# Loading stT one phase earlier than xT, and placing both groups of score matmuls together

**Trace summary.** One profiled execution on the slowest core, in us unless ns is written; L12 is line 12 of the kernel. 1 busy time (PEld: TensorE's weight loads), 2 busy tenths in 40 slices (PEclk: granted clock), 3 DMA queues, 4 the chain that ended last, 5 costly groups with the idle time before them and its releaser, 6 DMA issues.

```text
span 1250.8 us, 16109 instructions
## 1 busy us (share of the span) xinstructions
PE 1235.3 (99%) x5888; PEld 1005.2 (80%) x5888; DVE 666.4 (53%) x1098; ACT 468.1 (37%) x782; POOL 107.0 (9%) x167
## 2 busy tenths in 40 slices
PE   8989999999999999999999999999999999999998
PEld 5767777777878788988888888888888888888887
DVE  5656445465766753465545554446444565445333
ACT  6753434332332321244433433334433343333221
POOL 0000000034455450000000000000000000000000
PEclk9999999999999999999999999999999999999999
DMA  9975353546666531635543154440544504442043
GB/s 313 307 225 170 125 165 110 164 130 199 211 219 197 187 107 68 236 118 168 176 120 126 40 170 119 125 153 1 183 121 126 177 1 151 123 129 69 34 135 118
DMA packets 113702, 181.84 MB, mean 145 GB/s; under 512 B 16097, under 2 KB 42721, under 8 KB 111585
## 3 DMA queue, kind: packets, MB, share of 16 engines
q1 hardware_dynamic: 96032, 163.88, 41.5%
q10 hardware_dynamic: 17600, 17.04, 3.9%
HBM read 129.50 MB, written 51.38 MB: 145 GB/s over the span
## 4 chain that ended last, share of the span: by engine, by line
PE 97%; DMA 1%; DVE 1%; ACT 0%; SPq 0%; issue 0%; ACTq 0%; DVEq 0%
PE acc L1417 30%; PE acc L1306 15%; PE ab L1318 15%; PE ab L1410 14%; PE att L1410 10%; PE acc L1291 3%; PE att L1261 2%; PE ab L1328 2%; PE ab L1507 2%; PE att L1243 1%; PE att L1252 1%; PE att L1225 1%; PE ab L1225 1%; DMA raw_p<-in_w 1%; PE att L1267 0%; DMA stT<-in_state_t 0%
## 5 line engine op out<-in xcount | busy, mean ns | idle before, releaser
L1417 PE MATMUL acc<-wbig,mid 128*128 128x512 f32 x1632 | 391.5, 389 | 0.9 <-DVE mid L1119 0.9
L1417 PEld LDWEIGHTS acc<-wbig,mid 128*128 128x128 f32 x1632 | 305.3, 188 | 64.5 <-DVE mid L1119 1.9
L1306 PE MATMUL acc<-mid,wb 128*128 128x512 f32 (+1 forms) x864 | 200.4, 381 | 0.0
L1318 PE MATMUL ab<-at,sw 128*128 128x512 f32 x768 | 197.2, 400 | 0.0
L1410 PE MATMUL ab<-xc,ring 128*128 128x512 f32 x768 | 194.4, 389 | 0.9 <-ACT x2a L872 0.9
L1306 PEld LDWEIGHTS acc<-mid,wb 128*128 128x128 f32 x864 | 154.4, 188 | 30.7 <-issue 1.8
L1318 PEld LDWEIGHTS ab<-at,sw 128*128 128x128 f32 x768 | 140.4, 189 | 42.8 <-issue 15.5
L1410 PEld LDWEIGHTS ab<-xc,ring 128*128 128x128 f32 x768 | 144.0, 188 | 31.1 <-ACT x2a L872 1.3
L1410 PE MATMUL att<-xc,ring 128*128 128x512 f32 x576 | 146.1, 389 | 0.0
L1410 PEld LDWEIGHTS att<-xc,ring 128*128 128x128 f32 x576 | 108.1, 188 | 22.4
L1040 DVE TENSOR_TENSOR left<-left,ab 128x512 f32<-128x512 f32 (+1 forms) x72 | 47.3, 657 | 139.3 <-PE ab L1318 124.9
(11 more groups left out here) (118 smaller groups left out, 1214.5 us busy)
## 6 DMA issues: line engine op xcount, KB each, us to landing
ring<-combos SPq DMA_DIRECT2D x256, 256.0 KB, 2.7
combos<-comb_out SPq DMA_DIRECT2D x16, 1024.0 KB, 4.7
raw<-sw_scratch SPq DMA_DIRECT2D x232, 64.0 KB, 2.0
sw_scratch<-stage_a ACTq DMA_DIRECT2D x39, 256.0 KB, 3.9
xT<-in_x_t SPq DMA_DIRECT2D x8, 1024.0 KB, 6.9
xR<-in_x SPq DMA_DIRECT2D x8, 1024.0 KB, 5.7
x_scratch<-ystage SPq DMA_DIRECT2D x8, 1024.0 KB, 4.2
out<-ystage SPq DMA_DIRECT2D x8, 1024.0 KB, 4.7
```

The costliest lines, as they stand in the source:

```text
L1306: last = pe.matmul(acc[:, o, 0:cols], w, r, start=m == 0 and i == 0, stop=m == MA - 1 and i == 2)
L1318: last = pe.matmul(bank, w, r, start=g == 0 and i == 0, stop=g == G - 1 and i == 2)
L1417: last = pe.matmul(acc[:, o, :], w, r, start=begin and nth == 0, stop=end and nth == 2)
```

**Timings so far.**

- median of 3 runs: 1255.04 us (1254.51 to 1257.99)
- the profiled execution's own time: 1252.92 us
- its span: 1250.8 us
- PE busy: 1235.3 us (99%)
- DVE / ACT / POOL busy: 53% / 37% / 9%
- DMA: 181.84 MB, mean 145 GB/s
- chain that ended last: PE 97%, DMA 1%, DVE 1%
- matmuls of the scores (L1243): 1% of the chain

**Task.**

```python
def _attn_ref(x, state):                       # x (8, 8, 512, 64), state (8, 8, 32, 64)
    scores = scale * np.matmul(x, state.transpose(0, 1, 3, 2))
    a = softmax(scores)                        # spelled out with max, exp, sum + 1e-09
    xread = np.matmul(a, state)
    scores2 = scale * np.matmul(state, x.transpose(0, 1, 3, 2))
    a2 = softmax(scores2)
    sread = np.matmul(a2, x)
    return np.concatenate([xread, sread], axis=2)

def _moe_ref(x, w1, w2, w3, w_out):            # 4608 tokens x 512, d_ff 1024
    return (x @ w1) * (x @ w2) @ w3 @ w_out

def _moe2_ref(x, w_in, w_out):                 # 512 -> 2048 -> 512
    h = x @ w_in
    return (h * np.clip(h + 3.0, 0.0, 6.0) / 6.0) @ w_out
```

**Patch.** The loads for the scores of the next unit are split. The four `stT` transfers are issued as soon as both score groups of this unit have been computed (in the blocks at `m == 2`, in the prologue ahead of the `xR` load); the `xT` transfer stays where it was, after the unit's last step. On TensorE the matmuls of both score groups stand in the slot of the first one; the slot of the second holds none. The other engines' steps stay in their slots.

```diff
-            def load_scores(b):
-                sp.dma_start(xT[:, :, :], x_t[b].rearrange("(k h) d s -> (h d) k s", h=2))\
-                    .then_inc(scores_in, DMA)
+            def load_states_of(b):
                 for h2 in range(2):
                     for par in range(2):
...
                         sp.dma_start(dst[:, :, par, col:col + NS], src).then_inc(scores_in, DMA)
 
+            def load_x(b):
+                sp.dma_start(xT[:, :, :], x_t[b].rearrange("(k h) d s -> (h d) k s", h=2))\
+                    .then_inc(scores_in, DMA)
+
...
+            def next_states(u):
+                for g in range(G):
+                    sp.wait_ge(filled[g], used_before(u) + 1)
+                load_states_of(u + 1)
+
             def next_reads(u):
                 sp.wait_ge(filled[1], used_before(u) + 4)
                 load_reads(u + 1)
 
             def next_scores(u):
                 sp.wait_ge(filled[1], used_before(u) + 5)
-                load_scores(u + 1)
+                load_x(u + 1)
...
-            load_scores(0)
+            load_x(0)
+            load_states_of(0)
             load_to("wout", 5)
             load_states(1)
             load_to("wout", 7)
             load_reads(0)
             load_to("w3", FOLDS - 2)
+            next_states(0)
             next_reads(0)
             load_to("sw", HELD - 1)
             next_scores(0)
...
                     if m == 2 and t <= B - 3:
+                        next_states(t + 1)
                         next_reads(t + 1)
                     if m == 4 and t <= B - 3:
                         next_scores(t + 1)
...
-            def step(i, u):
-
-                kind, g = STEP[i]
-                bank = att[:, i % 2, :]
-                if not (isinstance(u, int) and u == 0 and i < 2):
-                    pe.wait_ge(drained[i % 2], used_before(u) + i // 2)
-                if kind == "scores":
-                    if g == 0:
-                        pe.wait_ge(scores_in, 5 * DMA * (u + 1))
+            def scores(u):
+
+                for g in range(G):
+                    if not (isinstance(u, int) and u == 0):
+                        pe.wait_ge(drained[g], used_before(u))
+                pe.wait_ge(scores_in, 5 * DMA * (u + 1))
+                for g in range(G):
                     for pair in range(2):
                         rows = slice(pair * D, (pair + 1) * D)
                         k = 2 * g + pair
-                        last = pe.matmul(bank[rows], stT[:, k, rows], xT[:, k, :],
+                        last = pe.matmul(att[rows, g, :], stT[:, k, rows], xT[:, k, :],
                                          start=True, stop=True)
-                elif kind in ("tscores", "texp"):
+                    last.then_inc(filled[g], 1)
+
+            def step(i, u):
+
+                kind, g = STEP[i]
+                bank = att[:, i % 2, :]
+                if kind == "scores":
+                    if g == 0:
+                        scores(u)
+                    return
+                pe.wait_ge(drained[i % 2], used_before(u) + i // 2)
+                if kind in ("tscores", "texp"):
```

More of the change, by code:

```diff
@@ L1229, in pieces @@
                             last.then_inc(signals[h2], 1)
+            def scores(u):
[4 more added lines that the diff above has]
+                for g in range(G):
+                    for pair in range(2):
+                        rows = slice(pair * D, (pair + 1) * D)
+                        k = 2 * g + pair
+                        last = pe.matmul(att[rows, g, :], stT[:, k, rows], xT[:, k, :],
+                                         start=True, stop=True)
+                    last.then_inc(filled[g], 1)
             def step(i, u):
@@ L1234, in step @@
                 bank = att[:, i % 2, :]
-                if not (isinstance(u, int) and u == 0 and i < 2):
-                    pe.wait_ge(drained[i % 2], used_before(u) + i // 2)
                 if kind == "scores":
                     if g == 0:
-                        pe.wait_ge(scores_in, 5 * DMA * (u + 1))
-                    for pair in range(2):
-                        rows = slice(pair * D, (pair + 1) * D)
-                        k = 2 * g + pair
-                        last = pe.matmul(bank[rows], stT[:, k, rows], xT[:, k, :],
-                                         start=True, stop=True)
-                elif kind in ("tscores", "texp"):
+                        scores(u)
+                    return
+                pe.wait_ge(drained[i % 2], used_before(u) + i // 2)
+                if kind in ("tscores", "texp"):
                     if kind == "tscores":
```

**After the run.** The edit hardly moved the run time (-0.29%).

| | before | after |
|---|---|---|
| median | 1256.17 us (20 runs) | 1252.77 us (20 runs) |
| lowest, highest | 1253.70, 1260.34 | 1248.31, 1256.29 |
| ratio, 95% interval | | 0.9971 (0.9960 to 0.9981) |
| profiled execution, time / span | 1252.92 / 1250.8 us | 1254.24 / 1252.6 us |

A forecast was written before the change was run, and what follows sets the result against it. The prediction took TensorE, busy 99% of the span, to bound the kernel. Its terms, 2.4 + 1.2 + 1.1 = 4.7 us off 1255.04, gave 1250.3 us, range 1247.8 to 1254.8.

The forecast's parts named there:

- likeliest case: Whole kernel: faster by over 0.3%, below 1251.3 us, chance 0.63; within 0.3% had 0.33, slower 0.04.
- term of 2.4 us for a shorter pause: First scores of block 0: stT loaded early, xT lands at 78.1 instead of a start at 80.84; about 2.4 us.
- term of 1.2 us for the clock: Behind the pause before block 0: most of 1.56 us lost to a lowered clock comes back, counted as 1.2 us.
- term of 1.1 us for fewer switches: Score groups together save one switch between matmul kinds per unit: some 0.16 us, times seven blocks, 1.1 us.
- feared side: Prologue: stT transfers delay weight loads of 62 to 66 us, xT issued 2 us later, time stays about 1255.5 us.

**Why the prediction came out nearly right, and which terms of it were wrong.**

**The outcome.** 4.7 us off (1250.3 us) had been forecast; 3.4 us were measured (1256.17 to 1252.77, ratio 0.9971, 0.9960 to 0.9981), so faster, within the range, and at 0.29% right at the bound of 0.3%, beyond which the forecast had put its likeliest case. The main cause is the grouping of the score matmuls, worth 2.3 to 2.4 us in the profiles: with the matmuls together and the loads as before the kernel was faster by 2.0 us (ratio 0.9984, 0.9971 to 0.9997), and in the profiles the stretch from the scores of block 0 to the end is 2.3 to 2.4 us shorter (1167.6 and 1167.7 against 1170.0 us), 0.36 us in each of the six later groups of scores and 0.28 us in block 0, give or take 0.2 us of scatter. The early stT loads alone gave 2.1 and 2.4 us between the medians in two runs (ratios 0.9981 and 0.9983, both intervals below 1). The parts add to 4.1 to 4.4 us against 3.4 to 3.6 for the whole; the intervals are too wide to tell a difference. That the sum came out as near as it did is in part luck: the shorter pause had been put too high by about 2 us and the grouping too low by 1.2 to 1.3, and the two errors cancel in part.

**The bottleneck** was read rightly: TensorE is busy for 99% of the span, nothing waits for these loads in the later blocks, and all that the loads can give inside the span lies in the prologue, in the pause ahead of block 0 and the clock behind it. Another 0.3 us of their gain lies outside the span: the time of an execution exceeds its span by 1.7 us with early stT loads and by 2.0 us without, in the mean.

**The term of 2.4 us for a shorter pause was too large.** The step that failed was that the last stT transfer lets TensorE start, and that xT alone lands 5.7 us after its issue. The trace did say both, but the five transfers count up one semaphore, and which of them landed when is inferred there, not recorded. With stT out of the way the same view gives 8.2, 8.2 and 7.6 us for the landing of xT. From its issue to its use xT took 8.45, 8.1 and 8.2 us in three profiles with stT behind it, and 8.36, 8.34 and 7.76 us in three with stT landed long before: 0.1 us less in the mean. So taking stT away from behind xT gave next to nothing, and xT's own transfer still held TensorE. (Whether stT costs nothing there, or the weight loads pushed back ahead of xT made up for it, these runs do not separate.) With stT issued ahead of xT, xT went out 2.95 us later and was used 6.35 us after its issue; the pause was 4.0 us instead of 3.2, and the kernel 0.15% slower. So the time that xT needs is not fixed either; that a backlog sets it fits the DMA engines, which are full from 70 to 80 us, but was not tested by itself. The pause right ahead of the scores was 3.2, 2.95 and 2.9 us with stT behind xT, and 2.85, 2.2 and 0.7 us with stT early; but in the last two TensorE had waited 0.7 and 1.4 us for a weight tile (`w3s`) 5 to 6 us earlier. With that counted the six are 3.2, 2.95, 2.9 and 2.85, 2.9, 2.1 us: 0.4 us less in the mean, in place of the 2.4.

**The term of 1.2 us for the clock** is real in some executions and absent in others. Where the granted clock fell behind the pause (to 0.54 to 0.69 of full speed in the windows behind it, that is 1.2 instead of 2.4 GHz for most of them), the way from the scores of block 0 to the next unit's took 57.95 us with the matmuls apart; in the two profiles with early stT where it did not fall, 56.38 and 56.39 us. That is 1.57 and 1.56 us, just the 1.56 worked out beforehand. But a pause of 2.17 us still lost the clock and one of 2.85 us did not. Over all executions the mean granted clock was 0.9972 before, 0.9977 and 0.9979 with early stT alone, 0.9974 with the whole change, and 0.9969 with the grouping alone. So early loads seem to spare it more often, by 0.0005 to 0.0007 of some 1250 us of span, an estimate of 0.6 to 0.9 us; against the scatter between executions (0.995 to 1.0) that is an association, not shown as the cause. The Trainium skill, TensorE: Matmul & The Clock Gate, section "What's actually happening", calls the number of matmuls that run slow at the start of a kernel "run-variable". If the same holds behind a pause, one trace before and one after cannot price it, and the profiles here agree.

**The term of 1.1 us for fewer switches was too small.** It measured 2.3 to 2.4 us: 0.36 us in each of six blocks and a little less in block 0. The estimate had only looked at six fp32r matmuls behind one score group (1.59 us against 1.43), and its 1.43 was half of twelve that stand behind f32 transposes (2.86 us, 421.02 to 423.88) and so were not undisturbed; twelve between other fp32r matmuls took 2.72 (406.83 to 409.55), so six of them 1.36. The other fp32r six are slowed too (1.53), and the second score group itself costs 0.86 us instead of 1.01 when it follows the first directly. It isn't the number of switches between kinds alone: with the second group put directly ahead of the f32 transposes, and so with as few switches as the changed kernel has, only 0.08 us per block was saved and the kernel was no faster (1.0008, 0.9993 to 1.0022). Why only score groups side by side give the gain stays open.

**The feared side**, that earlier stT transfers push the weight loads of the prologue back and make TensorE stall earlier, came true in part. ScalarE waited for a weight load (`raw_p<-in_w`, at 69 us before) 2.2 us in the changed kernel, and 1.0, 2.7 and 1.9 us in the three other runs with early stT loads; in the four with stT and xT loaded together it was 1.0, 0.3, 0.2 and 1.0 us. TensorE then stood 0.7, 0, 1.4 and 0.5 us for the next `w3s`, which ScalarE prepares behind that load, and never in the other four. It is 0.7 us in the changed kernel's profile, not 2, and xT was not issued later by it. The larger pause, 2.1 us at 42 us, came some 20 us before the first early stT load and stands in profiles with the prologue untouched.

**How far the whole pause is worth going after**: with xT issued ahead of the last eight loads of the prologue, beside the change, the pause ahead of the scores vanished, the clock stayed full behind it, and the kernel took 1251.04 us against 1256.62 (0.9952, 0.9936 to 0.9968), some 2.4 us more than the change itself gave.

**What stays open.** Why the clock falls after some pauses and not after others of the same length, and what the early stT loads gain by: 0.3 us outside the span, 0.4 us of shorter pauses and the 0.6 to 0.9 us estimated for the clock make 1.3 to 1.6 of the 2.1 to 2.4 us between the medians.

**What to carry to other kernels.**

When several transfers count up one semaphore, the releaser the trace names is only inferred; take the time from issue to use of each one, and look at whether the DMA engines are full, before calling one of them the last. When a pause gets shorter, look whether another one ahead of it has taken its place. Small f32 matmuls between fp32r ones cost more than their own time on both sides: put like beside like, and take the price from starts over the whole stretch, not from the one group behind. And before two traces are subtracted, set each profiled time beside its own timed runs, and compare from a common event on.

**What the runs showed of the hardware.**

- Four f32 score matmuls with 64 columns of weights each (eight records in the trace) took 1.87 us standing together and 1.01 us for each two standing apart; twelve 128x512 fp32r matmuls behind them took 2.90 us undivided, and 1.59 + 1.53 us in two parts with a score group ahead of each.
- Four f32 transposes directly behind a score group took 0.41 us by starts (421.20 to 421.61), against 0.35 behind fp32r matmuls (417.49 to 417.84).
- A 1 MB transfer was used 8.45 us after its issue with the DMA engines full, and 6.35 us after it when issued 2.95 us later behind the same loads.
- The same 1 MB transfer shows 5.7 us from issue to landing with four small ones behind it on the same semaphore, and 8.2 us with those landed long before.
- Time minus span of an execution was 2.0 us in the mean before and 1.7 us after, and the ranges hardly touch (1.92 to 2.29 us with stT loaded beside xT, 1.61 to 1.95 with stT early).
- After a pause of 2.17 us TensorE worked at 0.55 of full speed for 3.5 us in one execution; after one of 2.85 us in another kernel it stayed at full speed.
